# Attention and two feed-forward layers on one core: rows loaded four to a partition, and a new start of the first pair

## What was changed

Rows of q, k and v are read with four neighbouring rows to a partition instead of rows 128 apart, the tables that match this order are loaded, and `finish` puts the tokens back in order while it writes `xT`. The tails' tables are loaded with one transfer each for both heads. VectorE rotates head 1 of the first pair directly behind head 0, and the low parts of head 0 follow as the first entry of its list. GpSimd waits for both of these rotations before it begins pair 1. The five FIRST lists and the slots of the first jobs are new; the steady ones are as before.

```diff
-    PE_FIRST = order("prep0@0 S00@0 S01@0 prep1@0 prep0@1 S02@0 S03@0 prep1@1 S10@0 ST@0 S11@0 S12@0 S13@0 prep0@2 "
-                     "S00@1 S01@1 S02@1 S03@1 S10@1 ST@1 prep1@2 S11@1 S12@1 X00@0 X01@0 X02@0 XT@0 XQ@0 X03@0 X10@0 "
...
+    PE_FIRST = order("prep0@0 prep1@0 S00@0 S01@0 S02@0 S03@0 prep0@1 ST@0 S10@0 X00@0 X01@0 prep1@1 X02@0 XQ@0 X03@0 "
+                     "S11@0 S12@0 S13@0 prep0@2 S00@1 S01@1 S02@1 S03@1 prep1@2 S10@1 S11@1 S12@1 XT@0 S13@1 ST@1 "
...
-    ACT_FIRST = order("qk0@0 exp00@0 qk1@0 qk0@1 exp01@0 exp02@0 exp03@0 qk1@1 expT@0 exp10@0 exp11@0 exp12@0 exp13@0 "
...
+    ACT_FIRST = order("qk0@0 qk1@0 exp00@0 exp01@0 qk0@1 exp02@0 exp03@0 expT@0 hi00@0 qk1@1 hi01@0 hiQ@0 hi02@0 hi03@0 "
...
-    DVE_FIRST = order("klo0@0 max00@0 max01@0 klo1@0 klo0@1 max02@0 max03@0 klo1@1 maxT@0 max10@0 max11@0 max12@0 "
...
+    DVE_FIRST = order("klo0@0 klo1@0 max00@0 max01@0 max02@0 max03@0 klo0@1 maxT@0 max10@0 lo00@0 klo1@1 lo01@0 loQ@0 "
...
             def mains(t, g):
-                return t[g, 0:MAIN, :].rearrange("(t p) d -> p t d", p=P)
+                return t[g, 0:MAIN, :].rearrange("(p t) d -> p t d", t=NM)
...
                     pool.wait_ge(inv_in[p % 2], 48 * (p // 2 + 1))
-                    pool.tensor_tensor(xT[:, t, b:b + S], osum[p % 2][:], inv_row[:], ALU.mult).then_inc(x_done, 1)
+                    pool.tensor_tensor(xT[:, t, b:b + MAIN].rearrange("d (p j) -> d j p", j=NM),
+                                       osum[p % 2][:, 0:MAIN].rearrange("d (j p) -> d j p", j=NM),
+                                       inv_row[:, 0:MAIN].rearrange("d (j p) -> d j p", j=NM), ALU.mult)
+                    pool.tensor_tensor(xT[:, t, b + MAIN:b + S], osum[p % 2][:, MAIN:S], inv_row[:, MAIN:S], ALU.mult).then_inc(x_done, 1)
...
                 pool.wait_ge(tabs_in, 32)
-                pool.wait_ge(tab_tails_in, 64)
+                pool.wait_ge(tab_tails_in, 32)
...
                 first_sums(pool, 0, NM, NM + 1, tails_step, first_tails)
+                pool.wait_ge(first_rotated, 2)
...
-                for tab, src in ((cos, q_cos), (sin, q_sin)):
+                for tab, src in ((cos, k_cos), (sin, k_sin)):
                     act.dma_start(tab[:, 0:NM, :], src[:, 0:NM, :]).then_inc(tabs_in, 16)
-                for tab, src in ((cos, q_cos), (sin, q_sin)):
-                    for h in range(2):
-                        act.dma_start(tab[rows_of(h), NM, :], src[0:TAIL, NM, :]).then_inc(tab_tails_in, 16)
+                for tab, src in ((cos, k_cos), (sin, k_sin)):
+                    act.dma_start(tab[:, NM, :], src[0:TAIL, NM, :].unsqueeze(0).broadcast_to([2, TAIL, HALF])).then_inc(tab_tails_in, 16)
...
                     if p == 0:
-                        return first_low(1) if h == 1 else None
+                        return qk_first(h)
...
                 first_products(dve, 1, NM + 1, TILES, slice(0, NM), first_step)
-                first_low(0)
                 first_sums(dve, 1, NM + 1, TILES, first_step, first_rotated)
```

More of the change, by code:

```diff
@@ L76, in fused_kernel @@
     BANK_ORDER = (2, 3, 7, 6, 0, 1, 4, 5)
-    PE_FIRST = order("prep0@0 S00@0 S01@0 prep1@0 prep0@1 S02@0 S03@0 prep1@1 S10@0 ST@0 S11@0 S12@0 S13@0 prep0@2 "
[4 rows of a table removed]
-    ACT_FIRST = order("qk0@0 exp00@0 qk1@0 qk0@1 exp01@0 exp02@0 exp03@0 qk1@1 expT@0 exp10@0 exp11@0 exp12@0 exp13@0 "
[4 rows of a table removed]
-    DVE_FIRST = order("klo0@0 max00@0 max01@0 klo1@0 klo0@1 max02@0 max03@0 klo1@1 maxT@0 max10@0 max11@0 max12@0 "
[5 rows of a table removed]
-    POOL_FIRST = order("rot0@1 rot1@1 rot0@2 rot1@2 V0@0 vlo0@0 V1@0 eps@0 vlo1@0 rot0@3 rot1@3 V0@1 vlo0@1 eps@1 rot0@4 "
-                       "rot1@4 V1@1 V0@2 vlo1@1")
[L95 to L100, removed]
+    PE_FIRST = order("prep0@0 prep1@0 S00@0 S01@0 S02@0 S03@0 prep0@1 ST@0 S10@0 X00@0 X01@0 prep1@1 X02@0 XQ@0 X03@0 "
[4 rows of a table added]
+    ACT_FIRST = order("qk0@0 qk1@0 exp00@0 exp01@0 qk0@1 exp02@0 exp03@0 expT@0 hi00@0 qk1@1 hi01@0 hiQ@0 hi02@0 hi03@0 "
[5 rows of a table added]
+    DVE_FIRST = order("klo0@0 klo1@0 max00@0 max01@0 max02@0 max03@0 klo0@1 maxT@0 max10@0 lo00@0 klo1@1 lo01@0 loQ@0 "
[5 rows of a table added]
+    POOL_FIRST = order("rot0@1 rot1@1 rot0@2 rot1@2 rot0@3 V0@0 V1@0 vlo0@0 eps@0 rot1@3 V0@1 vlo1@0 vlo0@1 rot0@4 eps@1 "
+                       "rot1@4 V1@1 V0@2 vlo1@1")
+    SP_FIRST = order("load0@2 qcopy0@1 load1@2 kcopy0@1 qcopy1@1 kcopy1@1 load0@3 load1@3 qcopy0@2 qcopy1@2 kcopy0@2 "
+                     "kcopy1@2 load0@4 loadv0@1 qcopy0@3 qcopy1@3 load1@4 load0@5 kcopy0@3 loadv1@1 loadv0@2 kcopy1@3 "
+                     "put@0 get@0 qcopy0@4 qcopy1@4 load1@5")
+    FIRST_SLOTS = [0, 0, 0, 3, 2, 1, 0, 3, 2, 0, 3, 3, 0, 1, 6, 1, 0, 3, 2, 0, 3, 1, 0, 3, 1, 2, 0, 3, 1, 2, 0, 3, 2,
+                   6, 1, 0, 1, 3, 2, 3, 1, 3, 0, 2, 1, 3, 0, 1, 4, 5, 1, 3, 0, 1, 1, 7, 4, 6, 0, 1, 2, 3, 0, 1, 2, 7,
+                   0, 2, 3, 3, 2, 1, 0]
     FIRST = -4
@@ L790, in half, with qk_first @@
                     dve.tensor_copy(osum[p % 2][rows_of(h), :], row(banks("PV", p, h), 0)[rows_of(1 - h), :]).then_inc(half_done, 1)
-                def first_low(h):
+                def qk_first(h):
                     low = Q[h][0][D:P, h * TAIL:h * TAIL + S]
```

## The program it belongs to

```python
B, H, S, D = 4, 8, 576, 64            # q, k, v: (B, H, S, D); positions S = 576
def rotate(x):                        # cos, sin: (S, 32), by position
    x1, x2 = x[..., :32], x[..., 32:]
    return concatenate([x1 * cos - x2 * sin, x1 * sin + x2 * cos], -1)
scores = rotate(q) @ rotate(k).T / sqrt(D)
attn = exp(scores - max(scores)); attn /= sum(attn) + 1e-9
x = (attn @ v).transpose(0, 2, 1, 3).reshape(2304, 512)
h = maximum(x @ moe_w_in, 0)          # 512 x 2048
x = (s * h * h + b) @ moe_w_out       # 2048 x 512
h = x @ moe2_w_in
out = (h * sigmoid(1.702 * h)) @ moe2_w_out
```

## Baseline

| | before |
|---|---|
| time, median of 3 runs | 1125.55 us (1124.21 to 1125.8) |
| profiled execution, its time | 1125.85 us |
| its span | 1124.0 us |
| TensorE busy | 1090.9 us, 97% |
| VectorE busy | 551.0 us, 49% |
| ScalarE busy | 500.2 us, 45% |
| GpSimd busy | 245.5 us, 22% |
| DMA packets | 96111, 59.47 MB, 62992 of them under 512 B |

### Its profile

How to read it: one execution, slowest core, us unless ns; L and a number is a source line. 1 busy time by engine, 2 the same in 40 slices (tenths; PEclk the granted TensorE clock), 3 DMA queues, 4 the chain that set the end, 5 groups by cost and what they waited for, 6 DMA issues and landing times.

```text
span 1124.0 us, 16892 instructions
## 1 busy us (share of the span) xinstructions
PE 1090.9 (97%) x6522; PEld 1037.1 (92%) x6522; DVE 551.0 (49%) x877; ACT 500.2 (45%) x1029; POOL 245.5 (22%) x258
## 2 busy tenths in 40 slices
PE   5899999999999999999999999999999999999998
PEld 4799999899899999999999999999999999999997
DVE  5888888888766433333333346532333332233322
ACT  3887787878655323232323245522222232222222
POOL 6778787886630000000000000000000000000000
PEclk9999999999999999999999999999999999999999
DMA  4565656554234100000000013200000000000000
GB/s 98 131 143 127 143 142 158 123 133 106 76 97 131 56 1 1 1 1 1 1 1 1 1 51 120 93 1 1 29 1 29 1 6 23 1 29 1 29 1 29
DMA packets 96111, 59.47 MB, mean 53 GB/s; under 512 B 62992, under 2 KB 83744, under 8 KB 96032
## 3 DMA queue, kind: packets, MB, share of 16 engines
q1 hardware_dynamic: 95136, 57.90, 20.1%
q10 hardware_dynamic: 896, 0.49, 0.1%
HBM read 35.88 MB, written 4.79 MB: 36 GB/s over the span
## 4 chain that ended last, share of the span: by engine, by line
PE 86%; DVE 6%; ACT 4%; issue 3%; POOL 0%; DMA 0%; ACTq 0%; DVEq 0%; POOLq 0%
PE psum L904 36%; PE psum L876 35%; PE psum L633 5%; PE psum L561 4%; PE psum L587 3%; DVE Xlo L770 2%; PE psum L576 2%; ACT E L685 2%; DVE negmax L760 1%; DVE QK L804 1%; ACT QK L736 1%; DVE Xlo L774 1%; DVE XTlo L778 1%; ACT Xhi L704 1%; ACT O L716 1%
## 5 line engine op out<-in xcount | busy, mean ns | idle before, releaser
L876 PE MATMUL psum<-xhi,Wlo 128*128 128x384 f32 x768 | 257.8, 336 | 0.0
L876 PE MATMUL psum<-xhi,Whi 128*128 128x384 f32 x768 | 257.6, 335 | 0.0
L876 PE MATMUL psum<-xlo,Whi 128*128 128x384 f32 x768 | 257.2, 335 | 0.0
L876 PEld LDWEIGHTS psum<-xhi,Whi 128*128 128x128 f32 x768 | 144.3, 188 | 4.2
L876 PEld LDWEIGHTS psum<-xlo,Whi 128*128 128x128 f32 x768 | 144.2, 188 | 4.1
L876 PEld LDWEIGHTS psum<-xhi,Wlo 128*128 128x128 f32 x768 | 144.2, 188 | 0.0
L1036 DVE SCALAR_TENSOR_TENSOR glo<-act,sb_sb,ghi 128x384 fp32r<-128x384 f32 x96 | 59.4, 619 | 144.2 <-ACT ghi L1011 144.2
L1011 ACT ACTIVATE ghi<-act,sb_sb 128x384 fp32r<-128x384 f32 x96 | 59.2, 617 | 157.8 <-PE psum L904 146.7
L904 PE MATMUL psum<-ghi,Whi 128*128 128x384 f32 x384 | 128.4, 334 | 0.2 <-DVE glo L1036 0.2
L1039 DVE TENSOR_TENSOR glo<-act,ghi 128x384 fp32r<-128x384 f32 x96 | 53.6, 559 | 152.3 <-ACT ghi L1013 152.3
L904 PE MATMUL psum<-glo,Whi 128*128 128x384 f32 x384 | 128.3, 334 | 0.0
(11 more groups left out here) (104 smaller groups left out, 1832.9 us busy)
## 6 DMA issues: line engine op xcount, KB each, us to landing
Q<-QK SPq DMA_DIRECT2D x60, 144.0 KB, 2.5
QK<-QK SPq DMA_DIRECT2D x30, 288.0 KB, 3.3
wraw<-in_moe_w_in_dram SPq DMA_DIRECT2D x32, 256.0 KB, 2.7
wraw<-in_moe_w_out_dram SPq DMA_DIRECT2D x32, 256.0 KB, 3.0
vraw<-in_v_dram SPq DMA_DIRECT2D x32, 128.0 KB, 3.1
raw<-in_q_dram SPq DMA_DIRECT2D x30, 128.0 KB, 2.5
raw<-in_k_dram SPq DMA_DIRECT2D x30, 128.0 KB, 2.6
inv_row<-inv_dram SPq DMA_DIRECT2D x16, 144.0 KB, 3.1
```

The costliest lines, as they stand in the source:

```text
L876: mm = pe.matmul(hps(n), w[i][:, kt * P:(kt + 1) * P], x[C % 2][:, kt, :], start=kt == 0 and j == 0, stop=kt == KT - 1 and j == 2)
```

## Expected

TensorE was taken as nearly full in steady attention and the feed-forward part, so only its idle time could be won: 1125.55 - 1.2 - 1.5 = 1122.85, say 1122.8 us, range 1119.3 to 1125.6.

## Timing with the edit

Change in run time: -0.18%.

| | before | after |
|---|---|---|
| median of 14 runs each | 1124.20 us (1123.3 to 1126.52) | 1122.37 us (1121.83 to 1122.88) |
| ratio | | 0.9982, 95% interval 0.9975 to 0.999 |
| profiled span | 1124.0 us | 1120.4 us |
| DMA packets | 96111 | 83763 |

The kernel is 1.8 us faster. The time lies inside the predicted range.

The account below looks back on a forecast made before the run.

Parts of the forecast that it names:

- TensorE's idle time behind the start: TensorE between 10.4 and 30 us: a third of its 4.67 us idle time goes, head 1's sums running earlier; -1.5 us.
- The prediction's way to slower: Early pairs: exponentials start later, buffers are handed on worse, GpSimd's strided product delays rotations; about 1128 us, slower-by-over-0.2% chance 0.09.
- The earlier first transpose: Kernel start: two of four tail-table issues go, so GpSimd and TensorE begin earlier, TensorE near 9.3 us; -1.2 us.
- GpSimd's strided product: GpSimd's last product per pair becomes a strided and a small one, 0.3 us more each, on a slack engine; 0.
- Cheaper loads: Loads of queries, keys and values: fewer packets make them cheaper, but no steady wait ends on them; 0 to -1 us.

## Review

### Why the prediction was right, and where it was wrong

The main cause of the gain is the new start of the first pair: head 1's rotation directly behind head 0's, together with the new order of the first jobs. With only these (and GpSimd's wait for the rotations) put into the kernel before, and rows and tables as they were, the kernel took 1122.47 us, against 1122.37 us for the whole change and 1124.1 us to 1124.2 us before.

- **TensorE's idle time behind the start, forecast at -1.5 us: right.** In the profiled executions it is idle 19.19 us before and 17.61 us after, from its first instruction to the feed-forward part, 1.58 us less. The path was as forecast: head 1's sums begin at 10.60 us instead of 14.20 us, head 0's first scores start where they did (14.42 us, before 14.43 us), and head 1's first scores start at 20.32 us instead of 24.31 us, the 4 us sooner that were forecast. The size, "a third" of the early idle time, was estimated without a working, and that it came out so near is in part luck. Both halves of the start are needed. With VectorE's rotation of head 1 put back behind head 0's low parts TensorE waited 2.81 us for VectorE's last sum and the kernel took 1127.32 us; with the old lists put back it took 1124.64 us, no gain. The prediction's way to slower began at the same place, head 1's transposes ahead of the first scores; what makes it real is that these transposes wait when the sums come late, not the buffers that it named.
- **The earlier first transpose, forecast at -1.2 us: wrong.** The step was that with two of the four transfers of the tails' tables gone, GpSimd and then TensorE would begin 1.2 us sooner, for their issues' 1.28 us. That number was misread: it is the time of the two sine issues, of which one goes; of the cosine pair the other goes, and the one cosine issue left took 1.22 us where two had taken 1.17 us. The last tail table was issued 0.85 us sooner, but GpSimd began 0.15 us later (7.76 us, before 7.61 us), and TensorE only 0.18 us sooner. The landing of the data, not the issue of the transfer, ended this wait: from the last issue's end to GpSimd's start 3.3 us passed before, and 4.3 us after. All traces say the same. With four transfers GpSimd began at 7.45 to 7.61 us (three traces), with two and grouped rows at 7.76 to 8.21 us (four traces), with two and rows apart at 8.54 us (one trace): two transfers, each of which reads its table for both heads, land later than four. At the same time the rows of q and k are in flight on the other queue. The Trainium skill, DMA: Bandwidth & Descriptors, in Queues, rings and completion order, says that both queues use the same 16 DMA engines and that the increment that reports a transfer lands only after every earlier write of the DMA engine, across its queues. The traces agree in that an earlier issue brought no earlier landing; no run here separates this from plain contention.
- **The pace of TensorE: left out of the sum, and about as large as the idle time in the traced pair.** The prediction quoted the granted clock of 0.83 between 20 and 30 us and gave it no term. The same work up to the feed-forward part kept TensorE busy 289.27 us before and 287.63 us after, 1.64 us less. Before, the record falls to the 1.2 GHz level from about 23.3 to 26.7 us; after, it stays at 1.00. The fall is not in every execution: of 52 runs of the kernel before, 33 had a mean granted clock of 0.999 or more and 19 had 0.998. The medians of the two groups were 1123.9 us and 1125.7 us among the first 31 runs and again among the other 21. None of the 14 runs of the changed kernel was below 0.999. So by medians the new start wins 1123.9 - 1122.4 = 1.5 us where the kernel before has no fall, and it takes away a loss of 1.8 us which that kernel suffers in more than a third of its runs. The traced execution of the kernel before was one with the fall; this is why the traces are 3.6 us apart and the medians 1.8 us. The Trainium skill, TensorE: Matmul & The Clock Gate, Part 1, says that the gate follows how busy TensorE has lately been, between just these two levels; the trace agrees: the fall comes behind a stretch (18 to 23.3 us) in which TensorE was busy 3.65 of 5.27 us. There is no trace of an execution of this kernel without the fall, so what differed in it is open.
- **Could pace alone have done it? In part.** With products of zeros on TensorE ahead of its first transpose, which bring the kernel before to full pace from the start, it took 1123.04 us. Six of its ten runs, with a median of 1122.9 us, were 1.0 us faster than the kernel before without a fall (1123.9 us); the other four still took 1124.5 us or more. The same products ahead of the changed kernel gave 1122.22 us, next to nothing. So full pace from the first transpose is worth up to 1 us to the old order but does not last there; the new order reaches it sooner by itself (the clock record begins at 15.3 us instead of 19.9 us) and keeps it. At like early pace the new order is still 0.8 us ahead. That the new start is the cause is shown; how its 1.8 us divide between less waiting and sooner or steadier pace is known only this roughly.
- **GpSimd's strided product, forecast at 0: right.** It costs 1.70 us a pair instead of 1.48 us, 0.2 us more and not 0.3 us, and no loss comes of it: the whole change, which has it, and the new start alone, which has the contiguous product, both stand at 0.9982 of the kernel before.
- **GpSimd's wait for the first rotations: not in the sum, and nothing was lost by it in the trace.** GpSimd waits 1.96 us for VectorE's last sum and begins pair 1 at 11.97 us instead of 10.76 us, but TensorE takes up that pair's transposes at 17.97 us without idling. No run leaves this wait out alone.
- **Cheaper loads, forecast at 0 to -1 us: near 0.** Packets fall from 96111 to 83763, but the whole change and the start alone differ by 0.1 us. From issue to landing the 128 KB loads of q and k take a median of 2.7 and 2.8 us with grouped rows and took 2.5 and 2.6 us before, so they were not cheaper. The prediction had seen no wait that ends on them; there is one of GpSimd, 9.6 us in four pieces before and 4.3 us in two after, but with the start alone, rows apart, it is already down to 5.1 us. With rows apart and two table transfers the kernel took 1123.12 us, 0.7 us more than with either both or neither of the changes. Grouped rows may make up for what the two transfers lose at the start; as five of those eleven runs were as fast as the others, this is not shown.

That the forecast 1122.8 us lies 0.4 us from the measured 1122.37 us is luck in part. Of the -2.7 us, the -1.5 us was met in the traces' idle time and of the -1.2 us only 0.18 us came. The sum started at 1125.55 us, a median of three runs of which two look like runs with the fall; from the 14 runs' median of 1124.20 us it would have given 1121.5 us, 0.9 us too low. The clock, which had no term, is part of the measured 1.8 us.

### What to carry to other kernels

When several transfers are in flight, issue time saved is gained only if the trace shows the issue and not the landing as the end of the wait. When an early product is moved ahead on one engine, the other engines' orders must be changed with it; here either change alone gave nothing or lost 3 us. A stretch of low granted clock in the rows should get a term of its own in the sum, and a kernel whose runs lie in two groups should be judged by the share of each: a median of three runs can fall into either.

### What was not expected of the hardware

A granted clock shown as 1.00 at the start of these traces is not a measured one. In the changed kernel it is shown as 1.00 from 10 us on, yet four 128-column transposes take 1.06 us at 10.51 us and 0.60 us at 18.08 us. The clock record of that trace has its first entry at 15.3 us, at the full level, and that of the kernel before at 19.9 us. The first groups of matmuls behind these times, at 16.29 us and 20.58 us, are at full pace, and the groups begun ahead of them are not. With products of zeros from 1.60 us on the record begins at 5.9 us; up to there 64-column products start 0.107 us apart and behind it 0.059 us, and the first four transposes took 0.60 us at once. Durations and record thus agree; for the time ahead of the first entry only the durations tell the pace.

Two small transfers in the place of four did not come sooner. Issued 0.85 us sooner, they let GpSimd begin later in each of five traces than four did in each of three.
